# Decayed linear attention and two feed-forward layers: y moved in four transfers in place of eight, and the second chunk's y taken earlier in the order

## The diff under test

x_new's features are arranged otherwise. Of each half of y (even heads, odd heads), the first three blocks go as they are, in one transfer, to 48 whole partitions of x_new (partitions 0 to 47 and 48 to 95); the fourth block goes, in one transfer, spread over 16 partitions (96 to 111 and 112 to 127). That makes four transfers for a chunk in place of eight, the waits on y_moved count four, and the rows of w_in are permuted to match. On ScalarE the copy of the second chunk's y stands before the first chunk's split into x_hi. On SyncE's queue the second chunk's move stands before the last piece of the first input weights, and the loads of v, till now a part of load_chunk, stand behind the move of y.

```diff
--- before.py
+++ after.py
@@ -33,6 +33,7 @@
 WCH = 4
 MPC = MT // WCH
 Q = 16
+MOVES = 4
 IT2 = N1 * MT
 LAST = (N1 + N2) * MT
 X_AT = 7
@@ -204,18 +205,21 @@
                 wait(sp, qq_ready, s - 1)
                 for dst, src, done in ((a_in, alpha, a_loaded), (k_in, k, k_loaded), (q_in, q, q_loaded)):
                     sp.dma_start(dst[:, slot, :], src[batch, chunk, :, :]).then_inc(done[slot], Q)
+
+            def load_values(s):
                 wait(sp, inc_done, s - 1)
-                sp.dma_start(v_in[:, slot, :], v[batch, chunk, :, :]).then_inc(v_loaded[slot], Q)
+                sp.dma_start(v_in[:, s % 2, :], v[s // CPB, s % CPB, :, :]).then_inc(v_loaded[s % 2], Q)
 
             def move_y(s):
+
 
                 sp.wait_ge(y_ready, s + 1)
                 wait(sp, xlo_ready, s - 1)
                 for half in range(2):
-                    for p in range(PAIRS):
-                        to = half * HP + p * HD // 3
-                        sp.dma_start(x_new[to:to + HD // 3, s % 2, :, :],
-                                     y[half * HP:half * HP + HD, p * P:(p + 1) * P]).then_inc(y_moved, Q)
+                    rows = slice(half * HP, half * HP + HD)
+                    sp.dma_start(x_new[half * HD:(half + 1) * HD, s % 2, :, :], y[rows, 0:KD * P]).then_inc(y_moved, Q)
+                    to = 2 * HD + half * HD // 3
+                    sp.dma_start(x_new[to:to + HD // 3, s % 2, :, :], y[rows, KD * P:W]).then_inc(y_moved, Q)
 
             def load_weights(use, c):
                 j = use * WCH + c
@@ -247,29 +251,36 @@
                 sp.wait_ge(res_ready, (n + 1 + N1) * KD)
                 sp.dma_start(out[n, :, :, :], res[:, :, :]).then_inc(out_stored, Q)
 
-            load_chunk(0)
-            load_chunk(1)
+            for s in range(2):
+                load_chunk(s)
+                load_values(s)
             load_weights(0, 0)
             load_weights(0, 1)
             load_chunk(2)
+            load_values(2)
             load_weights(0, 2)
             move_y(0)
             load_chunk(3)
+            move_y(1)
+            load_values(3)
             load_weights(0, 3)
-            move_y(1)
             load_weights(1, 0)
             load_weights(1, 1)
             load_chunk(4)
             move_y(2)
+            load_values(4)
             load_weights(1, 2)
             load_chunk(5)
             move_y(3)
+            load_values(5)
             load_weights(1, 3)
             for s in range(6, CHUNKS + 2):
-
                 if s < CHUNKS:
                     load_chunk(s)
                 move_y(s - 2)
+                if s < CHUNKS:
+                    load_values(s)
+
                 for n in range(N1 - 1):
                     if begins(s - 2) + 5 <= (n + 1) * MT + LAG < begins(s - 1) + 5 and s - 1 < CHUNKS:
                         store_mid(n)
@@ -406,12 +417,12 @@
             def att_y(s):
                 room = room_of(s)
                 act.wait_ge(y_done, s + 1)
-                wait(act, y_moved, s * HEADS * Q)
+                wait(act, y_moved, s * MOVES * Q)
                 act.activation(room.pairs(y[0:HD, :]), room.a[0:HD, :, :], ACT.Copy)
                 act.activation(room.pairs(y[HP:HP + HD, :]), room.b[HP:HP + HD, :, :], ACT.Copy).then_inc(y_ready, 1)
 
             def att_x(s):
-                act.wait_ge(y_moved, (s + 1) * HEADS * Q)
+                act.wait_ge(y_moved, (s + 1) * MOVES * Q)
                 wait(act, up_done, tiles_to_ring(s) * MT)
                 act.activation(x_hi[:, :, s % RING * P:(s % RING + 1) * P], x_new[:, s % 2, :, :],
                                ACT.Copy).then_inc(xhi_ready, 1)
@@ -462,10 +473,10 @@
             for m in range(MPC):
                 split_win(m)
             att_kk_tok(1)
-            att_x(0)
             for m in range(MPC, 2 * MPC):
                 split_win(m)
             att_y(1)
+            att_x(0)
             for m in range(2 * MPC, 3 * MPC):
                 split_win(m)
             att_x(1)
@@ -738,7 +749,10 @@
 
     def by_place(w):
 
-        return w.reshape(PAIRS, 2, HD // 3, 3, FF).transpose(3, 1, 0, 2, 4).reshape(DM, FF)
+        heads = w.reshape(HEADS, HD, FF)
+        whole = heads[:2 * KD].reshape(KD, 2 * HD, FF)
+        split = heads[2 * KD:].reshape(2, HD // 3, 3, FF).transpose(2, 0, 1, 3).reshape(KD, 2 * HD // 3, FF)
+        return np.concatenate([whole, split], axis=1).reshape(DM, FF)
 
     given = dict(q=flat(feature_major(q, 0)), k=flat(feature_major(k, 0)), v=token_major(v), alpha=decays(alpha),
                  w1_in=by_place(moe_w_in), w1_out=moe_w_out, w2_in=moe2_w_in, w2_out=moe2_w_out)
```

## The computation

```python
def _attn_ref(q, k, v, alpha):          # (4, 8, 768, 48) each
    state = np.zeros((B, H, D, D))
    for t in range(S):
        state = alpha[:, :, t, :, None] * state + np.einsum('bhd,bhe->bhde', k[:, :, t], v[:, :, t])
        y[:, :, t] = np.einsum('bhd,bhde->bhe', q[:, :, t], state)
    return y
def _moe_ref(x, w_in, w_out):           # x 3072 x 384, w_in 384 x 2048, w_out 2048 x 384
    h = x @ w_in
    sp = np.where(h > 20.0, h, np.log1p(np.exp(np.minimum(h, 20.0))))
    return (h * np.tanh(sp)) @ w_out
def _moe2_ref(x, w_in, w_out):
    h = np.maximum(x @ w_in, 0.0)
    return h * h @ w_out
def reference(**kwargs):
    attn_out = _attn_ref(**attn_kwargs)
    x = attn_out.transpose(0, 2, 1, 3).reshape(B * S, H * D)
    return _moe2_ref(_moe_ref(x, **moe_kwargs), **moe2_kwargs)
```

## The kernel as it stood

| | |
|---|---|
| median of 3 runs | 953.81 us (952.96 to 955.09) |
| the profiled execution | 954.07 us, span 952.3 us |
| mean granted clock of TensorE | 0.979 |
| busy: TensorE, VectorE, ScalarE, GpSimd | 909.9, 637.0, 473.7, 212.9 us |
| share of the chain that ended last: TensorE, VectorE, ScalarE, DMA, SyncE's queue | 78%, 10%, 3%, 2%, 2% |
| transfers x_new<-y (192, 24.0 KB each) | 1.9 us from issue to landing, median |
| transfers stage<-w_in, stage<-w_out (8 each, 768.0 KB each) | 6.5 and 4.9 us, median |

### Its profile

The page is one execution under the profiler, slowest core; times in us unless marked ns, Lnnn a source line. Parts: engine busy times, 40 slices in busy tenths (PEclk is TensorE's granted clock), DMA queues, the critical chain, the costliest instruction groups (busy, mean ns, idle before and its releaser), DMA issues.

```text
span 952.3 us, 14501 instructions
## 1 busy us (share of the span) xinstructions
PE 909.9 (96%) x5340; PEld 759.4 (80%) x5340; DVE 637.0 (67%) x989; ACT 473.7 (50%) x904; POOL 212.9 (22%) x189
## 2 busy tenths in 40 slices
PE   6677998999999999999999999999999999999998
PEld 5577897888888888888877778888888888888886
DVE  6599897998999989999588976434234343243332
ACT  3554766766766766676675642232232322322322
POOL 4656232222222222222244553200000000000000
PEclk8788899999999999999999999999999999999999
DMA  8422321311221031120303121010010010000000
GB/s 283 140 88 89 101 64 56 100 54 58 90 84 51 18 118 59 55 86 9 108 1 132 56 80 66 1 67 0 1 67 1 1 67 1 34 1 1 34 1 34
DMA packets 37144, 56.07 MB, mean 59 GB/s; under 512 B 5200, under 2 KB 22352, under 8 KB 37072
## 3 DMA queue, kind: packets, MB, share of 16 engines
q1 hardware_dynamic: 37072, 55.13, 18.0%
HBM read 40.96 MB, written 9.44 MB: 53 GB/s over the span
## 4 chain that ended last, share of the span: by engine, by line
PE 78%; DVE 10%; issue 4%; ACT 3%; DMA 2%; SPq 2%; POOL 0%; DVEq 0%; ACTq 0%
PE acc_ps L367 36%; PE up_ps L349 12%; PE up_ps L350 12%; PE up_ps L351 12%; DVE e L578 2%; PE bank_a L307 2%; DVE e L566 2%; PE bank_a L330 2%; PE bank_a L324 2%; SPq L217 1%; ACT g_hi L445 1%; PE bank_t L312 1%; DVE kk L507 1%; PE bank_t L338 1%; DVE wout_hi L609 1%
## 5 line engine op out<-in xcount | busy, mean ns | idle before, releaser
L588 DVE TENSOR_TENSOR g_lo<-e,g_hi 128x512 fp32r<-128x512 f32 (+1 forms) x208 | 135.3, 651 | 236.9 <-ACT g_hi L445 236.6
L423 ACT ACTIVATE h<-up_ps 128x512 f32<-128x512 f32 (+1 forms) x208 | 117.0, 563 | 352.7 <-PE up_ps L351 352.6
L349 PE MATMUL up_ps<-x_hi,win_hi 128*128 128x512 f32 (+1 forms) x624 | 237.5, 381 | 14.3 <-DVE x_lo L559 14.3
L367 PE MATMUL acc_ps<-g_hi,wout_hi 128*128 128x512 f32 (+1 forms) x624 | 237.2, 380 | 11.4 <-DVE g_lo L588 8.6
L350 PE MATMUL up_ps<-x_lo,win_hi 128*128 128x512 f32 (+1 forms) x624 | 235.2, 377 | 0.0
L351 PE MATMUL up_ps<-x_hi,win_lo 128*128 128x512 f32 (+1 forms) x624 | 235.0, 377 | 0.0
L367 PE MATMUL acc_ps<-g_lo,wout_hi 128*128 128x512 f32 (+1 forms) x624 | 233.3, 374 | 0.0
L367 PE MATMUL acc_ps<-g_hi,wout_lo 128*128 128x512 f32 (+1 forms) x624 | 233.2, 374 | 0.0
L679 POOL TENSOR_TENSOR e<-e,r 128x512 f32<-128x512 f32 (+1 forms) x112 | 135.8, 1213 | 346.6 <-ACT r L439 346.6
L367 PEld LDWEIGHTS acc_ps<-g_hi,wout_hi 128*128 128x128 f32 x624 | 117.9, 189 | 38.2 <-issue 8.6
L349 PEld LDWEIGHTS up_ps<-x_hi,win_hi 128*128 128x128 f32 x624 | 119.7, 192 | 34.8 <-DVE x_lo L559 14.6
(11 more groups left out here) (80 smaller groups left out, 856.3 us busy)
## 6 DMA issues: line engine op xcount, KB each, us to landing
att_in<-alpha SPq DMA_DIRECT2D x24, 258.5 KB, 3.0
att_in<-k SPq DMA_DIRECT2D x24, 256.0 KB, 3.0
att_in<-q SPq DMA_DIRECT2D x24, 256.0 KB, 3.6
stage<-w_in SPq DMA_DIRECT2D x8, 768.0 KB, 6.5
stage<-w_out SPq DMA_DIRECT2D x8, 768.0 KB, 4.9
att_in<-v SPq DMA_DIRECT2D x24, 192.0 KB, 2.4
x_new<-y SPq DMA_DIRECT2D x192, 24.0 KB, 1.9
att_in<-mid_dram SPq DMA_DIRECT2D x6, 768.0 KB, 6.0
```

Of the source, the lines that this page charges most:

```text
L349: pe.matmul(bank, win_hi[:, c, w], x_hi[:, c, cols], start=(c == 0), stop=False)
L367: last = pe.matmul(acc_ps[c][:, wide], a, b, start=(m == 0 and i == 0), stop=(m == MT - 1 and i == 2))
L423: act.activation(h[:, it % HSLOT, wide], up_ps[it % 2][:, wide], func).then_inc(h_ready, 1)
L588: dve.tensor_tensor(g_lo[:, it % GSLOT, wide], e[:, it % ESLOT, wide], g_hi[:, it % GSLOT, wide].bitcast(F32), ALU.subtract).then_inc(glo_ ...
```

## Measured

Change in run time: -0.84%.

| | before | after |
|---|---|---|
| median | 953.7 us (952.96 to 955.09, 4 runs) | 945.92 us (945.16 to 946.91, 4 runs) |
| ratio after to before | | 0.9916, 95% interval 0.9904 to 0.9929 |
| span of the profiled execution | 952.3 us | 944.3 us |

The change makes the kernel 0.84% faster. In the kernel after, `up` runs on lines 360 to 362, `down` on 378, x_lo on 570, x_hi on 427, the copy of y on 421 and 422, and the move of y is issued on 220 and 222.

The account below looks back on a forecast made before the run. The chain was taken to run through y's move to the feed-forward rows in two places, TensorE mostly working without pause elsewhere. Net 4.5 us at the start plus 2.3 at the third tile made 6.8: 947.0 us, range 943.5 to 950.5.

Parts of the forecast that it names:

- the start: Before the first tile: first feed-forward matmul at about 25.5 us, 5.5 earlier, about 1 back for weights; net 4.5 us.
- the third tile: At the third tile's start: 2.5 us less issue against 2.6 us of TensorE idle, counted as 2.3 us gained.
- The wait for weights: At the start: last input and first output weights are issued behind the second move, so about 1 us may come back.
- The first move: At the start: last transfer issued by 15.2 us instead of 17.2, landing at 18 to 18.5 instead of 20.25.
- the second move: At the start: four issues end at 22.2 us, landing takes 1.9 to 3, x_hi and x_lo 1.1.
- The way it could have been slower: Late weights hold VectorE longer than the start gains, or a moved copy waits behind loads: 956 us; slower 0.02.

## Afterwards

### Why the prediction was right

The forecast was 947.0 us (943.5 to 950.5), the sum of 4.5 us at the start and 2.3 us at the third tile; 945.92 us were measured. The mechanism of the two waits was right. The sizes came out partly by luck: the third tile's idle gave less than was forecast, and the clock behind it, which the forecast left out, gave about as much as was missing and more.

**Main cause.** The kernel got faster because the move of a chunk's y costs SyncE's queue four issues in place of eight, at about 0.6 us each whatever their size (24 or 72 KB). With the four transfers alone, in the old order, the kernel took 947.8 us, -5.7 of the whole -7.8. With the new order alone it took 952.49 us, -1.0. What is left, 1.1 us, came only with both; it lies within the spread of these runs. The new arrangement of the features comes with the four transfers; with it kept and chunk 7's y alone moved in eight transfers, the kernel was 3.0 us slower than the changed one, so it is the number of transfers that counts there. The issues count at just two places, where TensorE has nothing else to do until the last x_lo: before the first tile, and before the third.

**The start: forecast 5.5 us less 1 for weights, net 4.5; measured 5.28 less 0.2, net 5.1.** The first feed-forward matmul came at 25.80 us in place of 31.08, forecast 25.5. The wait for weights came as forecast: VectorE waited 0.9 us for the first output weights, which are now issued at 24.44 us and land 6.22 us later. But little of it reached the time: right behind this wait the iterations ran only 0.23 us later than before, counted from the first feed-forward matmul, and 0.22 us just ahead of the third tile. The table of VectorE's waits from 20 to 60 us in the kernel after:

```profile
DVE wout_hi L620 <- DMA stage<-w_out: 0.9, 1, 0.9
```

Inside this term the split was off. The first move was to land at 18 to 18.5 us because its last issue would come 2 us earlier, and ScalarE got it at 19.66. It was held by the bytes queued ahead, not by its own issues: with four transfers in the old order it was there at 20.42, where eight had it at 20.28; with the last 768 KB load ahead of it, of input weights, issued behind it instead, each transfer landed in 2.5 to 3.0 us in place of 4.5 to 5.2. The Trainium skill's page "DMA: Bandwidth & Descriptors", section "Queues, rings and completion order", says that on each DMA engine descriptors are consumed in ring order; by that, a small transfer waits for the large loads issued before it, and this case's traces agree. Most of the lost microsecond came back in the second move: its last issue ended at 23.29 and ScalarE began x_hi at 24.64, 1.35 us later, where 1.9 to 3 had been allowed. That part is an error of counting that cancelled the other: the profile's time to landing runs from the start of an issue (22.70 + 1.9 us), and the forecast set it behind the issue's end, which counts the last 0.6 us twice.

**The third tile: forecast 2.3 us, measured 1.8 of wait and 1.6 of clock.** The idle before the tile fell from 2.57 to 0.78 us. This is the mis-sized term, twice over. It took 2.3 of the 2.5 us of issue time as saved idle. The issues of this move fell from 6.2 to 2.4 us, by 3.8, and only 1.8 of that is idle saved: before, ScalarE waited 1.90 us for this move's landing; after, it comes to x_hi straight from other work (at 139.83 us, the data being there since about 138.3), and that work sets the time. And the forecast put the clock at nothing, without a reason. In the trace of before, the 2.57 us of idle were followed by a granted clock of 0.57 over four microseconds (mostly the level of 1.2 GHz, 0.43 us from one matmul to the next); after 0.78 us of idle the clock stayed at 1.00 (2.4 GHz, 0.23 us). The stretch behind it, up to the second layer's first load, in which TensorE is nearly always busy, is 1.58 us shorter: it took 355.34 us in the two traces in which the clock fell there and 353.65 to 353.79 in the five in which it did not. With chunk 7 alone put back to eight transfers the kernel took 948.96 us, 3.0 more than the changed one; in its trace the wait grew by 1.1 us and the stretch behind by 1.58. With 20 filler matmuls in the idle time of the kernel before, the clock stayed at 1.00 and the stretch behind was 1.7 us shorter in the trace, while the median fell by 0.6 us only (interval -1.8 to +0.1). So the clock's cost is shown in the traces, and its share of the median is between that and nothing. The Trainium skill's page "TensorE: Matmul & The Clock Gate", Part 1, says that a gate sets the array's clock by how busy the engine has been; by that rule saved idle can be worth more than its length. The traces before and after agree; the trace of the new order alone has 2.01 us of idle at this place and no fall, so the length of the idle by itself doesn't say whether the clock falls.

**The way it could have been slower** (late weights holding VectorE longer than the start gained, 956 us) didn't come: the wait was 0.9 us against 5.28. With the new order alone it was 1.5 us, and of the 1.9 us gained at the first feed-forward matmul 0.8 was gone by the fourth iteration, which fits its 1.0 us in the median.

Single traces place the start within a microsecond only: the kernel with the fillers is the kernel before up to its first tile, and began that at 31.91 us in place of 31.08. The 2.57 us of idle are those of one trace too: its eight issues took 6.2 us, where eight took 5.7 us at this place in the traces of the new order alone and of the fillers. The gain of a typical execution at the third tile may be somewhat smaller.

Not separated: how the order's own parts (ScalarE's copy, the second move ahead of weights, the loads of v behind) share their microsecond was not tried.

### What to carry to other kernels

Where an engine waits for data that another queue passes on in small pieces, count the issues between the data being ready and the last landing, at those few places where nothing else is left to do; choosing the layout so that fewer, larger transfers do it was worth more here (5.7 us) than reordering around them (1.0). Then look at what is queued ahead of the first of them: here 768 KB ahead cost a small transfer about 2 us, and the issues saved in the first move brought little. Ask also what the waiting engine does next: once the data lands before that engine comes to it, further saved issues bring nothing. Price an idle stretch of TensorE at its length plus what the clock behind it may lose, and read both from the trace.

### What the runs showed of the hardware

The granted clock of TensorE fell to its lower level (1.2 GHz) right behind 2.57 us of idle, and about 1.3 us into the work that followed 1.91 us of idle; it did not fall after 2.01 us in the trace of the new order alone, nor after 0.78. Before that idle the engine had been busy (5.00 of 5 us in the kernel before). Nearly the same length of idle thus cost about 1.6 us in one kernel's trace and nothing in another's; what decides it stays open. Nor is the clock the same in every execution of the same instructions: 16 attention matmuls of the second chunk took 1.86 us in the trace of the kernel before and 1.08 us in that of the kernel with the fillers, which is the same program up to there.

A transfer on SyncE's queue took about 0.6 us to issue whether it moved 48 rows of 512 bytes or 48 rows of 1536 bytes (the medians before and after are 0.59 us); single ones took up to 1.8 us.

A transfer of 24 or 72 KB took 4.5 to 5.2 us to land with 768 KB of weights issued just ahead of it, and 2.5 to 3.0 us with that load issued behind it.
